# Three small reorderings and a later slot for one kept weight set in an attention and two-layer feed-forward kernel

**Trace summary.** One profiled execution on the slowest core, in us unless ns is written; L12 is line 12 of the kernel. 1 busy time (PEld: TensorE's weight loads), 2 busy tenths in 40 slices (PEclk: granted clock), 3 DMA queues, 4 the chain that ended last, 5 costly groups with the idle time before them and its releaser, 6 DMA issues.

```text
span 1576.5 us, 24844 instructions
## 1 busy us (share of the span) xinstructions
PE 1556.8 (99%) x9330; PEld 1436.2 (91%) x9330; DVE 1116.2 (71%) x1968; ACT 708.5 (45%) x1412; POOL 176.6 (11%) x193
## 2 busy tenths in 40 slices
PE   9999999999999999999999999999999999999999
PEld 6899999999999999999988888888888889999999
DVE  4555668877898778887855587557765685667666
ACT  4665567455675557655622243224421252233223
POOL 2654331000100001014300000000000000000000
PEclk9999999999999999999999999999999999999999
DMA  8343323332544335257566666766666667877866
GB/s 270 115 128 114 81 86 104 120 119 86 176 138 146 119 101 175 85 207 252 203 238 213 235 201 188 240 229 223 184 232 224 214 206 252 301 269 245 292 204 221
DMA packets 132518, 293.15 MB, mean 186 GB/s; under 512 B 13472, under 2 KB 41136, under 8 KB 132400
## 3 DMA queue, kind: packets, MB, share of 16 engines
q1 hardware_dynamic: 120560, 249.08, 49.9%
q0 software_dynamic: 11840, 42.48, 7.0%
HBM read 239.61 MB, written 51.90 MB: 185 GB/s over the span
## 4 chain that ended last, share of the span: by engine, by line
PE 87%; DVE 10%; ACT 1%; issue 1%; DMA 1%; POOL 0%; DVEq 0%; ACTq 0%; POOLq 0%
PE acc L1026 11%; PE side L813 9%; PE h L813 9%; PE side L814 9%; PE side L815 9%; PE h L815 9%; PE h L814 9%; PE acc L1030 6%; PE acc L813 5%; PE acc L815 5%; PE acc L814 5%; DVE piece L1466 2%; DVE mixed L1466 2%; DVE floats L1684 1%; DVE g L1466 1%
## 5 line engine op out<-in xcount | busy, mean ns | idle before, releaser
L1026 PE MATMUL acc<-g,w 128*128 128x288 f32 x1792 | 272.3, 294 | 0.0
L1026 PEld LDWEIGHTS acc<-g,w 128*128 128x128 f32 x1792 | 249.0, 188 | 0.0
L813 PE MATMUL h<-attn,mixed 128*128 128x288 f32 x512 | 157.8, 308 | 6.6 <-DVE g L1466 3.6
L1164 ACT ACTIVATE g<-floats 128x288 fp32r<-128x288 f32 x192 | 85.3, 444 | 171.2 <-DVE floats L1684 119.6
L1352 ACT ACTIVATE rows_b<-side 128x512 f32<-128x512 f32 (+1 forms) x60 | 33.4, 556 | 285.6 <-PE side L815 285.6
L1030 PE MATMUL acc<-g,w 128*128 128x288 f32 x896 | 156.3, 296 | 0.4 <-DVE g L1466 0.4
L815 PE MATMUL h<-attn,mixed 128*128 128x288 f32 x512 | 151.0, 295 | 0.0
L814 PE MATMUL h<-attn,mixed 128*128 128x288 f32 x512 | 150.9, 295 | 0.0
L1030 PEld LDWEIGHTS acc<-g,w 128*128 128x128 f32 x896 | 131.2, 188 | 0.8 <-DVE g L1466 0.8
L1164 ACT ACTIVATE piece<-floats 128x512 fp32r<-128x512 f32 (+3 forms) x217 | 128.6, 616 | 4.8 <-PE side L815 2.9
L1466 DVE TENSOR_TENSOR g<-floats,g 128x288 fp32r<-128x288 f32 x192 | 87.4, 455 | 50.5 <-ACT g L1164 49.1
(11 more groups left out here) (292 smaller groups left out, 3934.1 us busy)
## 6 DMA issues: line engine op xcount, KB each, us to landing
ring<-w_scratch SPq DMA_DIRECT2D x90, 512.0 KB, 4.4
wring<-d_scratch SPq DMA_DIRECT2D x168, 256.0 KB, 3.0
ring_c<-w_scratch SPq DMA_DIRECT2D x60, 512.0 KB, 4.0
w_scratch<-piece POOLq DMA_DIRECT2D x36, 512.0 KB, 3.8
floats<-w_in SPq DMA_DIRECT2D x64, 256.0 KB, 3.1
ring_b<-w_scratch SPq DMA_DIRECT2D x30, 512.0 KB, 5.1
d_scratch<-piece POOLq DMA_DIRECT2D x42, 256.0 KB, 3.7
ring<-d_scratch SPq DMA_DIRECT2D x42, 256.0 KB, 2.9
```

What stands on the lines that cost most here:

```text
L813: pe.matmul(dst, w[0], x[0], start=start, stop=False, **kw)
L1026: pe.matmul(acc[:, m, 0:CH], w2[:, j, x, m * P:(m + 1) * P], g[:, s % 2, 0, :], start=False, stop=False)
L1164: return nc.scalar.activation(dst, src, ACT.Copy, **kw)
```

**Old kernel.**

| | us |
|---|---|
| median of 3 runs (lowest, highest) | 1577.51 (1576.84, 1579.14) |
| profiled execution's own time | 1578.34 |
| its span | 1576.5 |
| TensorE busy (PE) | 1556.8, 99% |
| VectorE busy (DVE) | 1116.2, 71% |
| ScalarE busy (ACT) | 708.5, 45% |
| GpSimd busy (POOL) | 176.6, 11% |
| share of VectorE in the chain that ended last | 10% |

**Task.**

```python
def sm_attn(qq, kk, vv):
    s = scale * np.matmul(qq, kk.transpose(0, 1, 3, 2))
    s = s - np.max(s, axis=-1, keepdims=True)
    a = np.exp(s)
    a = a / (np.sum(a, axis=-1, keepdims=True) + 1e-09)
    return np.matmul(a, vv)
# q, k, v: 8 batches, 8 heads, 576 tokens, 64 wide; p: 32 rows a head
p_packed = sm_attn(p, k, v)
x = sm_attn(q, p_packed, p_packed)      # then reshaped to (4608, 512)
# first layer, d_ff 2048
h = x @ w_in
g = np.maximum(h, 0.0) + alpha * np.minimum(h, 0.0)
y = g @ w_out
# second layer, d_ff 1536
g = y @ w_gate
out = (g / (1 + np.exp(-g)) * (y @ w_val)) @ w_down
```

**Change tried.** The table of row factors for the packed attention is made by ScalarE, both halves at once, where VectorE made each half behind its reciprocal. The row sums of the second attention, where its normalisation comes late, are taken one slot later. At the end of a chunk the parts that move a mixing result out of PSUM now stand behind the copies of y, and in the other slots they stand as before. The set kept at slot 144 is kept at slot 151, with its sums in the memory of `ystage`, which adds a wait of the sums on the store of y, and one of the copies of y on the sums' last split.

```diff
@@ -99,6 +99,7 @@
         MID[s + 1].append(("exp1", b, half))
         BACK[s + 1].append(("rec", b, half))
     s = at + turn
+    MID[s].append(("table", b))
     for t in range(ST):
         if t:
             FRONT[s + t].append(("packed", b, t - 1))
@@ -112,7 +113,7 @@
     turn2[at].append(("turn2", b, c))
     BACK[at + 1].append(("max2", b, c))
     MID[at + 2].append(("exp2", b, c))
-    BACK[at + 2].append(("sum2", b, c))
+    BACK[at + (2 if norm == 3 else 3)].append(("sum2", b, c))
     BACK[at + norm].append(("norm2", b, c))
 
 
@@ -174,11 +175,13 @@
 
 
 
-KEEP_AT = [75, 98, 115, 120, 138, 144, 162, 179, 184, 204, 211, 216, 221, 226, 231, 236, 241, 246]
+KEEP_AT = [75, 98, 115, 120, 138, 151, 162, 179, 184, 204, 211, 216, 221, 226, 231, 236, 241, 246]
 assert len(KEEP_AT) == NKEEP
 
 SPREAD = 200
 
+
+STAGED = KEEP_AT.index(151)
 EARLY_KEEPS = sum(s + 2 < SLOTS - 2 * NT1 for s in KEEP_AT)
 for _j, _s in enumerate(KEEP_AT):
     for _i, _off in enumerate((0, 1, 3, 4) if _s < SPREAD else (0, 0, 1, 2)):
@@ -243,11 +246,10 @@
         PLAN.append(("set0",))
     if _s + 2 < SLOTS:
         PLAN.append(("gF", _s + 2))
-    PLAN += OUT[_s]
     if _s % NT1 < NT1 - 1:
-        PLAN += BACK[_s] + [("y", _s)]
+        PLAN += OUT[_s] + BACK[_s] + [("y", _s)]
     else:
-        PLAN += [("y", _s), ("ycopy", _s // NT1)] + BACK[_s]
+        PLAN += [("y", _s), ("ycopy", _s // NT1)] + OUT[_s] + BACK[_s]
 
 
 
@@ -575,7 +577,7 @@
             return 2 * T_HIGHS.index(step) + k + 1 if r == 0 else len(T_HIGHS) * (r + 1) + T_HIGHS.index(step) + 1
 
         def weight_sums(j):
-            return (f(4224, 1024) if j < EARLY_KEEPS else late_sums[:, :])
+            return (f(2880, 1024) if j == STAGED else f(4224, 1024) if j < EARLY_KEEPS else late_sums[:, :])
 
 
         def g_of(s):
@@ -1230,6 +1232,17 @@
                 once.wait_ge(attnF0_ready, half + 1)
                 copy(attn[:, 0, half, 0:CH], attnF[:, 0, half * CH:(half + 1) * CH]).then_inc(attn0_high, 1)
 
+            def table(b):
+
+                once.wait_ge(rec_ready, 2 * b)
+                if b == 1:
+                    once.wait_ge(sp_done, 2)
+                else:
+                    once.wait_ge(spread_done, b - 1)
+                for half in range(2):
+                    ins = copy(row_recs[:, half, :], row_heads[:, b % 2, :], scale=rec1[:, half:half + 1])
+                ins.then_inc(spread_ready, 1)
+
             def split_p(b):
                 once.wait_ge(scores1_done, 2 * (b - 1))
                 once.wait_ge(p_landed, 16 * b + 16)
@@ -1246,7 +1259,7 @@
                     once.wait_ge(rec_ready, 2 * (b - 1))
                 sums = before(e, "sums") // 2
                 if sums:
-                    once.wait_ge(*low_of(("s", sums - 1, 1)))
+                    once.wait_ge(*low_of(("s", sums - 2 if sums - 1 == STAGED else sums - 1, 1)))
                 nc.scalar.activation(s1[:, half, :].rearrange("p (c n) -> p c n", c=2), scores,
                                      ACT.Exp, bias=nmax1[:, half:half + 1], accum_out=sum1[:, half:half + 1]
                                      ).then_inc(exp1_done, 1)
@@ -1311,6 +1324,8 @@
 
             def y_copy(c):
                 once.wait_ge(y_stored, 16 * c)
+                if before(("sums", STAGED, 0), "ycopy") == c:
+                    once.wait_ge(*low_of(("s", STAGED, 1)))
                 for m in (0, 2):
                     once.wait_ge(y_bank_done, 3 * c + m + 1)
                     copy(ystage[:, m, :], acc[:, m, 0:CH]).then_inc(y_copied_act, 1)
@@ -1417,6 +1432,8 @@
                     packedT(e[1])
                 elif e[0] == "exp2":
                     exp2(e)
+                elif e[0] == "table":
+                    table(e[1])
                 elif e[0] == "mixAout":
                     mix_a(("mixA",) + e[1:])
                 elif e[0] == "mixout":
@@ -1480,7 +1497,10 @@
                     a12, a21 = a21, a12
                 s1_, s2_, s3_, s4_ = [weight_sums(j)[:, 256 * i:256 * i + 256] for i in range(4)]
                 if half == 0:
-                    once.wait_ge(turned, ST * firsts_before(e))
+                    if j == STAGED:
+                        once.wait_ge(y_stored, 16 * before(e, "ycopy"))
+                    else:
+                        once.wait_ge(turned, ST * firsts_before(e))
                     if j >= EARLY_KEEPS:
                         once.wait_ge(packed_done, B - 1)
                     if j:
@@ -1512,12 +1532,10 @@
                 n = NTH[e]
                 h = slice(half, half + 1)
                 once.wait_ge(exp1_done, n + 1)
+                once.wait_ge(spread_ready, b - 1)
                 nc.vector.tensor_scalar(eps1[:, h], sum1[:, h], EPS, None, ALU.add).then_inc(den1_step, 1)
                 once.wait_ge(den1_step, n + 1)
                 nc.vector.reciprocal(rec1[:, h], eps1[:, h]).then_inc(rec_ready, 1)
-                once.wait_ge(rec_ready, n + 1)
-                nc.vector.tensor_scalar(row_recs[:, half, :], row_heads[:, b % 2, :], rec1[:, h], None, ALU.mult
-                                        ).then_inc(spread_ready, 1)
 
             def max1_0(half):
                 once.wait_ge(s1_done, half + 1)
@@ -1542,7 +1560,7 @@
                                         over_head(row_recs[:, half, :]), ALU.mult).then_inc(sp_done, 1)
 
             def spread(b):
-                once.wait_ge(spread_ready, 2 * b)
+                once.wait_ge(spread_ready, b)
                 if b == 1:
                     once.wait_ge(pT_done, 2)
                 else:
```

**Forecast.** TensorE, busy for 99% of the span, was taken to bound the kernel, leaving only its waits for VectorE: 1.9 + 1.0 + 0.2 = 3.1 us, less 0.6, so 2.5 us less, 1575.0 us, range 1572.8 to 1577.3.

**Effect.** The edit saved 0.62% of the run time.

| | before | after |
|---|---|---|
| median (lowest to highest), 6 runs each, us | 1578.33 (1576.84 to 1579.36) | 1569.37 (1568.51 to 1570.70) |
| span of the profiled execution | 1576.5 | 1567.3 |
| VectorE busy | 1116.2 | 1110.6 |

The ratio is 0.9938 with a 95% interval of 0.9923 to 0.9953: faster, by 9.0 us in the medians. The forecast was 1575.0 us with a range of 1572.8 to 1577.3.

What follows compares the result with a forecast made beforehand.

Steps and rivals of the forecast that it cites:

- the row factors and the late row sums: Factors leave VectorE, late sums move by a slot: shorter lumps on VectorE where TensorE mostly does not wait, 0.2 us.
- The moved set: Near slot 149: keeping the set seven slots later unblocks the ring, winning 1.0 of TensorE's 1.57 us wait.
- the sums' return: Slots 148 to 155: the moved set's four sums, 1.7 us, and its splits come beside the next attention.
- VectorE's lump of 2.02 us: Near slot 149: after ScalarE's 1.19 us store wait, VectorE's splits come together ahead of the step that feeds h.
- The copies of y ahead of the mixing results: At two chunk ends, one at 441 us, TensorE's wait for the copies of y should go: 1.9 us.
- the two banks bear the later mixing result: At chunk ends the mixing result comes 0.8 us later, which its two banks should bear.
- The deduction of 0.6 us: Taken off the summed gain because a wait that goes can come back as another a few slots on.
- The way to slower: Moved sums and splits delay h's step in two or three slots by 1.6 us each, ScalarE's factors packed values: 1579.5 us.

**Why the prediction was wrong.**

The direction was right, the forecast of 2.5 us less was far too small: 9.0 us were measured, and the time fell outside the range.

**The main cause.** The change is faster because it takes away waits of TensorE for VectorE in the first layer, of three kinds, seen in how much earlier the steps that feed h start: 3.85 us before 233 us, where small VectorE operations had been held until a GpSimd subtraction ended; 2.73 us around slots 144 to 152, where the kept set had been; and 2.1 us, measured with that edit alone, at the ends of chunks. They make 8.7 of the 9.05 us by which the layer's last step stands earlier.

**The step that failed: the row factors and the late row sums, priced at 0.2 us.** They brought 3.85. The forecast said that TensorE mostly does not wait where they act, but its list of TensorE's waits began at 440 us, and it took VectorE's relief (0.23 us an operation) for all that they do. Before, the factors' operation had taken 1.00 us at 61 us and 0.91 at 70 us, and the addition of the row sums 1.10 at 152 us, each ending within 0.04 us of the end of a GpSimd subtraction, with a wait of TensorE of 1.72 us behind the last. With the row factors alone on ScalarE the kernel took 1575.89 us against 1579.39 for the kernel before measured beside it, and 3.34 of the 3.59 us that it had gained by 483 us came before 233 us, where GpSimd subtracts. The row sums stay in their slot in that kernel, are not held there, and TensorE waits 0.44 us behind them instead of 1.72. With the late row sums alone it took 1577.45 against the same 1579.39, with 1.72 us gained at 152 us. With the factors left on VectorE as four operations of one column, these ran in 0.58 us inside a subtraction and the steps behind them came 0.74 us earlier, in spite of the added work. So most of it is the hold, which had added 0.77 and 0.68 us to two operations of 0.23 us. That last kernel as a whole was not faster (1580.41 us against 1578.89), as the added work cost about 1 us later.

The Trainium skill, "SBUF — State Buffer", section "Who interferes with whom", says that `tensor_scalar` in a mode that uses both port pairs contends with GpSimd, and that the one that comes second is blocked until the first has finished. This case's trace agrees for 4 and 18 columns: five such operations begun inside a subtraction (61.14, 69.57, 150.91, 151.93 and 194.50 us) end within 0.04 us of its end, and a sixth, begun at 106.92 us only 0.11 us ahead of the end, took its usual 0.18 us. The same section says that a VectorE operation with two SBUF inputs contends as well: the multiplication of 128x576 at 227.24 us took 1.68 us instead of 0.75, and GpSimd's subtraction ended at 227.01 + 1.29 = 228.30 us. That hold is in the kernel after too, and TensorE still waits 0.7 us behind it.

**The moved set, priced at 1.0 us.** That the wait near 501 us would go was right; its size was not, and the store explains only a part of it. With the set alone moved to slot 151 the kernel took 1575.22 us against 1579.39. I took the 1.57 us that the largest wait showed for its cost and took over a third of it off in fear of the sums' return. The timeline gives 2.7 us. The shown idle time is less than the delay: a matmul takes 0.29 us and the next starts 0.13 us after it, so the first 0.16 us of a wait lie under the matmul in flight, and the first matmul behind it takes 0.40. In the kernel before:

```profile
499.07 1.21 PE L1026 MATMUL acc<-g,w 128*128 128x288 f32 x8
500.29 0.80 PE L1030 MATMUL acc<-g,w 128*128 128x288 f32 x4
502.65 0.40 PE L813 MATMUL h<-attn,mixed 128*128 128x288 f32 x1 [1.57 <-DVE floats L1684]
503.56 1.21 PE L1026 MATMUL acc<-g,w 128*128 128x288 f32 x8
505.13 0.79 PE L1030 MATMUL acc<-g,w 128*128 128x288 f32 x4 [0.37 <-DVE g L1466]
```

One slot earlier L1026 and L1030 start 1.05 us apart (496.68 and 497.73) and the next matmul 0.54 us on. Here they start 1.22 us apart with no wait shown, the next matmul 2.36 us on, the next L1026 0.91 us after that instead of 0.80, and that pair 1.57 us apart: 0.17 + 1.82 + 0.11 + 0.52 = 2.6 us lost for 1.94 shown. The sums and splits at slots 148 to 155 brought no wait back. And the profile had a short wait of ScalarE for the kept piece's store (1.19 us; five profiles that leave that stretch as it was have 0.95 to 3.26), so the usual time of before may contain more. The clock may add to it: in the profile with the row factors alone on ScalarE, where this wait was 3.06 us and TensorE waited 1.63 and 1.58 us behind it, the granted clock then fell to 1.2 GHz for 3.4 us. It averaged 0.999 in 13 of the 47 executions of before that were measured beside the single edits, and 1.0 in all 17 in which the set was moved or the store of y issued behind; but also 0.999 in two of the six of the kernel after, and where it fell in those is not shown. With only the store of y issued behind the set's first two stores, ScalarE's wait went, and the kernel took 1576.99 us against 1578.89, a gain of 1.3 us in the timeline. The forecast took VectorE's lump of 2.02 us for a result of the store's wait; without that wait the lump was still 2.02 us long, and TensorE still waited 0.5 us behind it. So about half of what moving the set gives in the profile is the store, and the rest goes only with the set's own work.

**The copies of y ahead of the mixing results, priced at 1.9 us: near in the sum, not in its parts.** With this order alone the kernel took 1578.15 us against 1579.39, with 2.1 us gained in the timeline. The two waits of 0.96 us were worth 1.22 us each. But the forecast let the two banks bear the later mixing result, and they do not quite: TensorE's next mixing matmul waits for it, which gives 0.39 and 0.37 us back and leaves 1.6 us at the two ends. Another 0.5 us come from a third chunk end, near 250 us, where TensorE had waited 0.24 us and which the forecast did not count. That these make up for each other is luck.

**The deduction of 0.6 us for waits that come back.** It named no place, and 0.76 us did come back, in those two waits for the mixing result. The net gains stand to the end of the layer. That the deduction comes near this is luck too.

**The way to slower** (1579.5 us, the set's work delaying two or three slots by 1.6 us each while the row factors on ScalarE hold up the packed values) did not occur: TensorE has no wait in 480 to 510 us, and from the first row factors on none of its waits in the first layer is ended by ScalarE.

**What to carry to other kernels.**

Before pricing a small operation that is moved off VectorE, compare its longest duration with its median over the whole kernel, and look at what GpSimd does where it is long: here 0.23 us of work cost 1.00. Read the waits of the engine that sets the pace over all of the stage where the change acts, and price a wait by how much later the next steps start, not by the idle time shown. After a reordering, look at the weight loads too: the wait that came back here shows at a weight load and at no matmul. A buffer that a store must leave can make its user's time vary from run to run; here taking it out of a crowded stretch gained 4.2 us in the median and 2.7 in one profile.

**What the runs showed of the hardware.**

- A VectorE TENSOR_SCALAR of 4 or 18 columns held by GpSimd waits for the whole rest of GpSimd's instruction, however small it is: the one begun at 194.50 us (0.17 us of work) ended at 195.73, GpSimd's at 194.40 + 1.29 = 195.69. Operations of one column (0.15 us), RECIPROCAL of 18 columns (0.27 us, begun 0.04 us after a subtraction) and TENSOR_REDUCE of 128x576 (0.74 to 0.75 us) took no longer with a GpSimd subtraction running than without.
- An operation that begins just ahead of GpSimd's is free: the addition at 190.83 us took 0.18 us in the kernel after, with a subtraction from 190.99 us on.
- The store of a kept piece issued right behind the 576 KB of y landed 6.45, 6.67, 6.68, 8.56 and 8.76 us after its issue in five profiles that leave the stretch as it was; ScalarE waited 0.95 to 3.26 us for it. Issued ahead of y it landed after 4.16 us.
- The granted clock of TensorE fell to 1.2 GHz at 501.07 us in the run of the row factors alone, after two waits of 1.63 and 1.58 us that ended 4.5 us apart, and was back at 2.4 GHz at 504.49 us. Matmuls of 288 columns started 0.24 us apart meanwhile, and 0.13 before and after. In the profile with the late row sums alone, after waits of 1.79 and 1.58 us as far apart, it did not fall.
